# Plain float32 values and first scores, moved roundings, and other block widths of MLP 1, in an attention and two-MLP kernel

### Which function is being tuned?

```python
scores = scale * np.matmul(q, k.transpose(0, 1, 3, 2))
rel = pos[:, None] - pos[None, :]
is_global = pos[None, :] < n_global
is_local = (rel >= 0) & (rel < n_local)
dist = np.where(is_global & ~is_local, float(n_local), np.abs(rel))
scores = np.where(is_global | is_local, scores - slopes * dist, -1e9)
a = np.exp(scores - scores.max(-1)); a = a / (a.sum(-1) + 1e-9)
x = heads_side_by_side(a @ v)                    # 1536 x 512
h = x @ w_in;  x = np.maximum(0.01 * h, h) @ w_out                  # MLP 1
h = x @ w_in2                                                       # MLP 2
P = a[0] + a[1]*h + a[2]*h**2 + a[3]*h**3
Q = 1.0 + abs(b[0])*abs(h) + abs(b[1])*h**2
out = (P / (Q + 1e-6)) @ w_out2
```

### Which lines change?

- Values are no longer split: each key tile is one product of plain float32 values and plain float32 transposed probabilities, in place of three `float32r` products. The window of values comes ready from memory (two tiles of 128 rows a load, 512 KB for 256 KB), in a ring of three.
- The scores of the first eight pairs are one plain float32 product a head, with 64 rows of contraction. Their keys are still split for later tiles, with the high part on GpSimd; their queries are not split.
- In the steps with MLP 1 the roundings of keys and queries move from VectorE to ACT, and in the first 16 steps the rounding of `w_out` moves from ACT to VectorE.
- MLP 1 goes in blocks of 256, 384, 512 and 384 tokens. The 40 pairs go into steps 0 to 14 without every fourth (12 pairs), and steps 16 to 43.

```diff
-BLOCKS = ((0, 0, 256), (0, 256, 512), (0, 768, 512), (0, 1280, 256),
+BLOCKS = ((0, 0, 256), (0, 256, 384), (0, 640, 512), (0, 1152, 384),
           (1, 0, 512), (1, 512, 512), (1, 1024, 512))
...
-    OVER = PAIRS - FIRST
-    ACT_WEIGHTS = NF
-    ACT_KEYS = FIRST + 2
+
+    PAIR_STEPS = ([n for n in range(NF) if n % 4 != 3] + list(range(NF, 2 * NF + 12)))
+    OVER = PAIR_STEPS[-1] + 1
...
+    def pair_at(n):
+
+        return FIRST + PAIR_STEPS.index(n) if n in PAIR_STEPS else None
+
+    def low_parts(j):
+
+        return j + 1 if j < FIRST else FIRST + 2 * (j - FIRST + 1)
+
+    def s_place(j, h):
+
+        return (2 * (j % 2) + h, 0) if j < FIRST else (6, h * W)
 
     def p_bank(j):
-        return 3 + (j + 2) % 3 if j < FIRST else 7
+        return 4 + j % 3 if j < FIRST else 7
 
     def o_column(j):
...
-        values = sb("values", [P, B, 2, 2, 512], F32R)
-        pt_hi = sb("pt_hi", [P, 2, 512], F32R)
-        pt_lo = sb("pt_lo", [P, 2, 512], F32R)
+
+        values = sb("values", [P, VRING, 2, 512], F32)
+        pt = sb("pt", [P, 2, 512], F32)
...
+                last = j - QKRING
+                if last >= 0:
+                    sp.wait_ge(qk_lo_done, low_parts(last))
+                    if last < FIRST:
+                        sp.wait_ge(s_ready, 2 * last + 2)
                 sp.dma_start(qk_in[:, j % QKRING].rearrange("p a c -> p (a c)"), qk_tiles[b_, t, hp]
                              ).then_inc(qk_in_s[j % QKRING], 16)
 
             def load_values(i):
                 b_, t = tile_of(i)
-                if i >= 2:
-                    sp.wait_ge(v_lo_done, i - 1)
-                sp.dma_start(v_in[:, i % 2], v_rows[b_, P * t:P * t + P]).then_inc(v_in_s[i % 2], 16)
+                if i >= VRING:
+                    sp.wait_ge(o_ready, KD * (i - VRING + 1))
+                sp.dma_start(values[:, i % VRING].rearrange("p a c -> p (a c)"), v_windows[b_, t]
+                             ).then_inc(v_in_s[i % VRING], 16)
...
-            def split_values(i):
-                b_, t = tile_of(i)
-                hi, lo = values[:, b_, t % 2, 0], values[:, b_, t % 2, 1]
-                pool.wait_ge(v_in_s[i % 2], 16 * (i // 2 + 1))
-                if t >= 2:
-                    pool.wait_ge(o_ready, KD * (i - 1))
-                    pool.wait_ge(v_moved, values_moved(i - 2))
-                pool.tensor_scalar(hi, v_in[:, i % 2], 1.0, 1.0, ALU.mult, ALU.mult).then_inc(v_hi_done, 1)
-                pool.wait_ge(v_hi_done, i + 1)
-                pool.tensor_tensor(lo, v_in[:, i % 2], hi.bitcast(F32), ALU.subtract).then_inc(v_lo_done, 1)
-
-            def move_values(i):
-                if keeps_globals(i):
-                    b_, t = tile_of(i)
-                    src, dst = (values[0:NGLOB, b_, s].rearrange("p a c -> p (a c)") for s in ((t + 1) % 2, t % 2))
-                    pool.wait_ge(o_ready, KD * (i + 1))
-                    pool.tensor_scalar(dst, src.bitcast(F32), 1.0, 1.0, ALU.mult, ALU.mult).then_inc(v_moved, 1)
+            def high_keys(j):
+                b_, t, hp = pair(j)
+                pool.wait_ge(qk_in_s[j % QKRING], 16 * (j // QKRING + 1))
+                pool.tensor_scalar(keys[:, b_, hp, 0, :, t % 2 * P:t % 2 * P + P],
+                                   qk_in[:, j % QKRING, 0].rearrange("p (h c) -> p h c", h=2),
+                                   1.0, 1.0, ALU.mult, ALU.mult).then_inc(k_first_done, 1)
 
             def move_keys(j):
...
-                    if n + 1 >= ACT_WEIGHTS:
+                    if n + 1 >= NF:
                         high_w_in(n + 1)
                     low_w_in(n + 1)
                 if 0 <= n - 1 < STEPS:
-                    if n - 1 >= ACT_WEIGHTS:
+                    if n - 1 >= NF:
                         high_w_out(n - 1)
                     low_w_out(n - 1)
-                if attend and j % KD == 0 and j // KD - 1 >= 2:
-                    move_values(j // KD - 1)
-                if attend and j % KD == 2 and j // KD + 1 < NT:
-                    split_values(j // KD + 1)
-                if attend and j + 1 < PAIRS:
+                if j is not None and j + 1 < PAIRS:
                     move_keys(j + 1)
                     scale_p(j + 1)
...
-                split_values(0)
+                high_keys(0)
                 pool.wait_ge(setup, FIRST_TILE_DONE)
-                for h in range(H):
+                for h in range(2):
                     make_table(h, OWN_FIRST)
                 for j in range(FIRST + 1):
+                    for h in range(2 * j + 2, min(2 * j + 4, H)):
+                        make_table(h, OWN_FIRST)
                     move_keys(j)
                     scale_p(j)
-                    if j == 1:
-                        split_values(1)
+                    if j + 1 < FIRST:
+                        high_keys(j + 1)
...
-                pe.wait_ge(qk_lo_done, 2 * j + 2)
-                if keys_moved(j - 2 * KD) and t >= 2:
-                    pe.wait_ge(k_moved, keys_moved(j - 2 * KD))
-                if 3 <= j < FIRST:
-                    pe.wait_ge(max_done, 2 * (j - 3) + 2)
-                elif j > FIRST:
-                    pe.wait_ge(max_done, 2 * (j - 1) + 2)
+                if j < FIRST:
+                    pe.wait_ge(qk_in_s[j % QKRING], 16 * (j // QKRING + 1))
+                    if j >= 2:
+                        pe.wait_ge(max_done, 2 * (j - 2) + 2)
+                else:
+                    pe.wait_ge(qk_lo_done, low_parts(j))
+                    if t >= 2:
+                        pe.wait_ge(k_moved, keys_moved(j - 2 * KD))
+                    if j == FIRST:
+                        pe.wait_ge(x_lo_done, 2 * FIRST - 4)
+                    else:
+                        pe.wait_ge(max_done, 2 * (j - 1) + 2)
                 for h in range(2):
-                    dst = ps[:, s_bank(j), h * W:h * W + width(j)]
-                    query = queries[:, j % QRING, h * P:(h + 1) * P]
-                    for part in range(2):
-                        mm = pe.matmul(dst, query, keys[:, b_, hp, part, h, 0:width(j)],
-                                       start=part == 0, stop=part == 1)
+                    bank, at = s_place(j, h)
+                    dst = ps[:, bank, at:at + width(j)]
+                    if j < FIRST:
+                        r = slice(h * D, (h + 1) * D)
+                        k_, q_ = (qk_in[r, j % QKRING, x, h * P:(h + 1) * P] for x in range(2))
+                        mm = pe.matmul(dst, q_, k_, start=True, stop=True)
+                    else:
+                        query = queries[:, j % QRING, h * P:(h + 1) * P]
+                        for part in range(2):
+                            mm = pe.matmul(dst, query, keys[:, b_, hp, part, h, 0:width(j)],
+                                           start=part == 0, stop=part == 1)
                     mm.then_inc(s_ready, 1)
...
-                b_, t, hp = pair(j)
-                pe.wait_ge(v_lo_done, j // KD + 1)
-                if t >= 2:
-                    pe.wait_ge(v_moved, values_moved(j // KD - 2))
-                pe.wait_ge(pt_lo_done, j + 1)
+                i, hp = divmod(j, KD)
+                t = tile_of(i)[1]
+                pe.wait_ge(v_in_s[i % VRING], 16 * (i // VRING + 1))
+                pe.wait_ge(pt_done, j + 1)
                 dst = ps[:, p_bank(j), o_column(j):o_column(j) + W]
                 last = width(j) // P - 1
-                cols = slice(hp * P, (hp + 1) * P)
                 for s in range(last + 1):
-                    c = slice(2 * s * P, 2 * (s + 1) * P)
-                    v_hi, v_lo = values[:, b_, s, 0, cols], values[:, b_, s, 1, cols]
-                    pe.matmul(dst, v_hi, pt_hi[:, j % 2, c], start=s == 0, stop=False)
-                    pe.matmul(dst, v_lo, pt_hi[:, j % 2, c], start=False, stop=False)
-                    mm = pe.matmul(dst, v_hi, pt_lo[:, j % 2, c], start=False, stop=s == last)
+                    mm = pe.matmul(dst, values[:, i % VRING, int(s == t % 2), hp * P:(hp + 1) * P],
+                                   pt[:, j % 2, 2 * s * P:2 * (s + 1) * P], start=s == 0, stop=s == last)
                 mm.then_inc(o_ready, 1)
...
-            def split_p(j):
+            def copy_p(j):
                 act.wait_ge(pT_ready, j + 1)
                 if j >= 2:
                     act.wait_ge(o_ready, j - 1)
                 c = slice(0, 2 * width(j))
-                act.activation(pt_hi[:, j % 2, c], ps[:, p_bank(j), c], ACT.Copy).then_inc(pt_hi_done, 1)
+                act.activation(pt[:, j % 2, c], ps[:, p_bank(j), c], ACT.Copy).then_inc(pt_done, 1)
...
-                if n + 1 < ACT_WEIGHTS:
+                j = pair_at(n) if attend else None
+                if n + 1 < NF:
                     high_w_in(n + 1)
-                if 0 <= n - 1 < ACT_WEIGHTS:
-                    high_w_out(n - 1)
-                if attend and j < PAIRS:
-                    split_p(j)
+                if j is not None:
```

(129 more changed lines are left out.)

### Where does the old version spend its time?

The page is one execution under the profiler, slowest core; times in us unless marked ns, Lnnn a source line. Parts: engine busy times, 40 slices in busy tenths (PEclk is TensorE's granted clock), DMA queues, the critical chain, the costliest instruction groups (busy, mean ns, idle before and its releaser), DMA issues.

```text
span 686.6 us, 10373 instructions
## 1 busy us (share of the span) xinstructions
PE 634.1 (92%) x3320; PEld 539.5 (79%) x3320; DVE 520.5 (76%) x1112; ACT 374.5 (55%) x833; POOL 506.4 (74%) x614
## 2 busy tenths in 40 slices
PE   1778888799999999999999889999999999999996
PEld 1567777788888888887889778788888888888885
DVE  5988988899888888852223225988888888888885
ACT  2776566555444445442223225766677666676664
POOL 4577768778888787766679999867767767776762
PEclk9999999999999999999999999999999999999999
DMA  6235344434243343122234343322215322152201
GB/s 214 93 124 190 102 153 154 130 120 152 93 136 125 101 145 120 67 69 90 95 106 138 123 142 134 123 92 94 93 63 191 108 99 92 62 185 95 89 2 61
DMA packets 27134, 78.35 MB, mean 114 GB/s; under 512 B 3521, under 2 KB 3521, under 8 KB 27073
## 3 DMA queue, kind: packets, MB, share of 16 engines
q1 hardware_dynamic: 27072, 77.61, 33.1%
HBM read 74.45 MB, written 3.15 MB: 113 GB/s over the span
## 4 chain that ended last, share of the span: by engine, by line
PE 66%; DVE 16%; POOL 8%; ACT 5%; issue 4%; DMA 0%; DVEq 0%; SPq 0%; POOLq 0%; ACTq 0%
PE ps L581 30%; PE ps L554 30%; POOL wo_lo L407 3%; POOL wi_lo L397 3%; DVE keys L894 2%; DVE queries L909 2%; PE ps L509 2%; PE ps L495 2%; DVE queries L898 1%; ACT pt_hi L687 1%; ACT wi_hi L702 1%; POOL wi_hi L392 1%; DVE pt_lo L935 1%; POOL wo_hi L402 1%; DVE ps L967 1%
## 5 line engine op out<-in xcount | busy, mean ns | idle before, releaser
L554 PE MATMUL ps<-xT_hi,wi_hi 128*128 128x512 f32 (+1 forms) x448 | 166.4, 371 | 3.5 <-POOL wi_lo L397 2.9
L554 PE MATMUL ps<-xT_lo,wi_hi 128*128 128x512 f32 (+1 forms) x448 | 161.8, 361 | 0.0
L554 PE MATMUL ps<-xT_hi,wi_lo 128*128 128x512 f32 (+1 forms) x448 | 161.8, 361 | 0.0
L397 POOL TENSOR_TENSOR wi_lo<-w_raw,wi_hi 128x512 fp32r<-128x512 f32 x112 | 145.0, 1294 | 12.8 <-ACT wi_hi L702 4.7
L407 POOL TENSOR_TENSOR wo_lo<-w_raw,wo_hi 128x512 fp32r<-128x512 f32 x112 | 145.9, 1302 | 8.0
L756 ACT ACTIVATE g_hi<-ps 128x512 fp32r<-128x512 f32 (+1 forms) x112 | 60.5, 540 | 72.4 <-DVE ps L967 64.4
L554 PEld LDWEIGHTS ps<-xT_hi,wi_hi 128*128 128x128 f32 x448 | 85.5, 191 | 17.8 <-POOL wi_lo L397 5.1
L554 PEld LDWEIGHTS ps<-xT_hi,wi_lo 128*128 128x128 f32 x448 | 85.5, 191 | 12.7
L554 PEld LDWEIGHTS ps<-xT_lo,wi_hi 128*128 128x128 f32 x448 | 85.7, 191 | 11.9
L402 POOL TENSOR_SCALAR wo_hi<-w_raw 128x512 fp32r<-128x512 f32 x96 | 60.0, 625 | 43.0 <-PE ps L581 43.0
L392 POOL TENSOR_SCALAR wi_hi<-w_raw 128x512 fp32r<-128x512 f32 x96 | 59.6, 621 | 41.4 <-PE ps L554 41.4
(11 more groups left out here) (80 smaller groups left out, 1317.4 us busy)
## 6 DMA issues: line engine op xcount, KB each, us to landing
w_raw<-in_w_steps_dram SPq DMA_DIRECT2D x112, 512.0 KB, 3.3
arena<-in_qk_dram SPq DMA_DIRECT2D x48, 256.0 KB, 2.7
arena<-in_v_rows_dram SPq DMA_DIRECT2D x12, 256.0 KB, 3.0
out_dram<-arena SPq DMA_DIRECT2D x12, 256.0 KB, 2.1
counts<-in_n_global_dram SPq DMA_DIRECT2D x1, 1.0 KB, 2.2
counts<-in_n_local_dram SPq DMA_DIRECT2D x1, 1.0 KB, 2.9
coef<-in_moe_a_dram SPq DMA_DIRECT2D x1, 2.0 KB, 4.6
coef<-in_moe_b_dram SPq DMA_DIRECT2D x1, 1.0 KB, 5.3
```

The source lines that it names most:

```text
L397: pool.tensor_tensor(wi_lo[:, n % 2], w_raw[:, n % WRING, 0:512], wi_hi[:, n % 2].bitcast(F32), ALU.subtract).then_inc(wi_lo_done, 1)
L554: mm = pe.matmul(dst, ws[:, n % 2, sl], xs[:, kd, tok], start=kd == 0 and part == 0, stop=kd == KD - 1 and part == 2)
```

### How fast was the old version?

| | before |
|---|---|
| time, median of 3 runs | 689.78 us |
| the profiled execution's own time | 688.36 us |
| its span | 686.6 us |
| granted TensorE clock, mean | 0.994 |
| TensorE matmul busy | 634.1 us (92%), 3320 products |
| TensorE weight load busy | 539.5 us (79%) |
| VectorE (DVE) busy | 520.5 us (76%) |
| ScalarE (ACT) busy | 374.5 us (55%) |
| GpSimd (POOL) busy | 506.4 us (74%) |
| TensorE, share of the chain that ended last | 66% |
| VectorE, GpSimd and ACT in that chain | 16%, 8%, 5% |

### Faster or slower?

Faster: a run takes 3.8% less time than it did.

The kernel takes 663.02 us (median of 4 runs, 661.37 to 663.52) for 689.3 us before on the same chip, a ratio of 0.9615 (95% interval 0.9592 to 0.9637): 26 us faster. The profiled execution took 663.52 us, its span is 661.7 us.

What follows compares the result with a forecast made beforehand. TensorE was taken to set the end only in parts of MLP 1, VectorE filling block 0's steps and GpSimd setting the last block's. Terms -21, +6.5, +3.5, -14, -3 and +2 summed to -26: 664 us, range 654 to 674.

Steps and rivals of the forecast that it cites:

- The strongest way to the other side: Values' products: at 1.2 us each, 1.7 us more in each of 40 steps, about 730 us; slower had chance 0.03.
- Block 0: First 256 tokens of MLP 1: 12 attention steps of about 5.2 us and four bare ones, 77 us for 98, -21.
- the four bare steps: Block 0's steps without a pair: about 3.7 us each.
- Last block of MLP 1: At 384 tokens TensorE needs 4.1 us over GpSimd's 3.92; 13 GpSimd-bound steps give back 1.06 us each, -14.
- 384-token steps with pairs and block starts: MLP 1: block starts, and GpSimd near its limit in 384-token steps with pairs, about +2 us.
- Four pairs moved into later steps: Four attention pairs move into TensorE-bound steps, costing +6.5 us.
- plain values, +3.5: Two plain float32 products, estimated 0.85 us, replace six filling 0.72 us: +3.5 us over the TensorE-bound steps.
- The lower bound of 0.63 us: Values: two products of 256 take at least 0.63 us, as four plain float32 transposes of 128 columns did.
- First eight pairs: They lose 0.7 us of VectorE work each, half of it hidden behind the exponentials: -3 us.

### Why was the prediction right, and where it was not?

**Main cause.** The values in plain float32 are what made the kernel faster, directly and by what they allow. With them alone the kernel took 678.3 us, 0.981 of before. They take 0.69 us a pair off VectorE (the probabilities' remainder) and 0.83 us a step off GpSimd (splitting and moving values). The other widths on top brought it to 670.3 us (0.971), but alone they made the kernel slower, 695.9 us for 691.3. The remaining step to 0.9615, about 6 us, belongs to the rest of the change, and there the roundings have no part that can be seen in the total: with them put back where they were the ratio was 0.9605.

**The total and the range.** 664 us was forecast, 663.0 measured, within 654 to 674. The strongest way to the other side, 1.2 us for a plain float32 product of 256 columns, did not come: it took 0.43 us.

**Block 0 (the first 256 tokens of MLP 1), -21 forecast, -24.6 measured.** A step with a pair of attention fell from 6.13 to 5.22 us, as forecast (5.2). The term was mis-sized in the four bare steps, those without a pair: 3.7 us were taken, the chain shows 2.87, all TensorE. Four times the difference is 3.3 us, nearly the whole of what was missing.

**The reason given for it was wrong in part.** The prediction put the shorter step down to VectorE's own work: 0.69 us of the probabilities' remainder, and 1.0 and 0.60 us of roundings, off it. Leaving out the remainder alone (with the new widths in both) brought block 0 only from 98.0 to 94.9 us; with GpSimd's values' work gone too it was 86.6. The 1.6 us of roundings, moved to ACT, brought 0.8 us of block 0: 74.3 us with them on VectorE, 73.5 on ACT, and the next block gave that back (97.5 and 98.8 us). VectorE was 88% busy in block 0 before, yet its busy time was in part waiting: its 256-wide key copy took 0.28 us at best and 1.01 us in the median, and 37 of the 38 such copies ended 0.15 us after an instruction of GpSimd. A sum of VectorE's recorded durations therefore overstated what VectorE itself had to do, and GpSimd's work, which the prediction left out of block 0, counted. That the sum still came out is two errors against each other: too much for VectorE's work, too little for the bare steps and for GpSimd. To that extent the close total is luck.

**Last block of MLP 1, -14 forecast, -13.7 measured.** GpSimd needed 3.92 us a step and TensorE 2.86 at 256 tokens; at 384 TensorE needs 4.16 and sets the step. This mechanism held as forecast.

**384-token steps with pairs and block starts, +2 forecast, some +4 measured** (6.17 us a step, against 5.92 from three quarters of a 512-token step, 4.13, a pair, 1.62, and the longer products of the values, 0.17). The prediction took the widths as a gain of their own. They are not: without plain values the 384-token steps with a pair took 6.8 us, with GpSimd alone on the chain for most of them, and ate more than the last block gave back. The right total rested on the values' work being gone from GpSimd, which the prediction didn't say.

**Four pairs moved into later steps, +6.5, and plain values, +3.5.** The two float32 products took 0.86 us for the 0.72 of six (0.85 were forecast), and the 512-token step with a pair 7.29 for 7.12. The lower bound of 0.63 us given with this term rested on one run of four transposes; the same four took 0.44 us one step on. The size was a good estimate, not one that the bound carried. Blocks two and three together came to -7.5 us where 128 tokens less are -22: +14.5 for these two terms and the one on the 384-token steps, 12 forecast.

**First eight pairs, -3 forecast, -3.6 measured.** Plain values alone gave 1.0 of it; but this stage differed by 1.3 to 1.6 us between kernels with the same code there (43.0 and 41.7 us, 44.0 and 45.6 us), so neither the shares nor the agreement mean much.

**Not foreseen: +2.5 us in MLP 2**, 0.9 of it with the wider last products of MLP 1, about 1.6 from a lower granted clock in the last twelve products (0.77 for 0.93 in the mean of the end), which also came and went between other kernels.

**Left open.** The last 6 us belong to the plain first scores and to leaving every fourth step of block 0 bare, which were not tried apart. Two kernels differ in just these two: the one with plain values and new widths, and the kernel after with the roundings put back. Their profiles say that the placing is worth 4.3 us: block 0 took 86.6 and 74.3 us, the two blocks that take in the moved pairs 197.2 and 205.2. The first scores show no gain in their own stage (41.7 and 42.1 us, within its scatter). Another 2.4 us lie behind the last product of TensorE, where the last output transfers landed after 4.5 us in the one (the median of three) and 2.0 us in the other; what made that is open.

### What carries over to other kernels?

When two engines that share work are both near full, ask of each part of a change what it takes off each of them, and try the parts alone: a new tile width that is worth 8 us behind a lighter GpSimd cost 4.5 us before it. A narrower step has less TensorE time to hide a fixed load behind, so a width is chosen after the load of the other engines, not on its own. And moving an operation from a busy engine to another gains little when the busy engine then waits for its result at the same place (here 20.7 us in 110, and 663.0 us for 663.4): look for what stands ahead of the operation in the receiving engine's order. Before durations are added up to an engine's load, compare the least with the median of the same instruction: 0.28 and 1.01 us here.

### What did the hardware show that was not expected?

VectorE's copies from SBUF to SBUF stretched to just behind the end of what GpSimd was doing. In the kernel before, the timeline of both engines (start us, us, engine, line, operation):

```profile
93.38 1.29 POOL L407 TENSOR_TENSOR wo_lo<-w_raw,wo_hi 128x512 fp32r<-128x512 f32 x1
93.80 1.02 DVE L894 TENSOR_SCALAR keys<-arena 128x256 fp32r<-128x256 f32 x1
94.64 1.08 POOL L379 TENSOR_SCALAR values<-values 32x1024 fp32r<-32x1024 f32 x1
94.74 1.13 DVE L898 TENSOR_SCALAR queries<-arena 128x256 fp32r<-128x256 f32 x1
```

GpSimd's operation ends at 94.67 and the copy at 94.82 us; the next pair ends at 95.72 and 95.87. Both copies end 0.15 us after GpSimd, and so do 37 of VectorE's 38 key copies in that kernel; the one that doesn't is the shortest. They took between 0.28 and 1.41 us:

```profile
L894 DVE TENSOR_SCALAR keys<-arena x38: 283/1012/1407, 45.5 to 293.2; 128x256 fp32r<-128x256 f32 x38
```

On ACT, in the kernel after, the same copy took 0.40 to 0.44 us all 40 times, though GpSimd was as busy:

```profile
L668 ACT ACTIVATE keys<-arena x40: 399/403/442, 29.9 to 278.8; 128x256 fp32r<-128x256 f32 x40
```

The Trainium skill, "SBUF — State Buffer", Who interferes with whom, says that VectorE in a two-port mode and GpSimd take a shared pair of ports as an exclusive lock, so that the second one waits for the first. The trace agrees with the waiting, by the 0.15 us above; which mode the copies ran in no run here shows. The wait does not go away with the copies: in the kernel after the next instruction of VectorE, the keys' remainder, ran into it (0.42 us in the median before, 1.52 us in most steps of the second block after, each ending 0.28 us after GpSimd). It also means that VectorE's mean durations, like the 1.0 us that the prediction used, hold waiting for GpSimd, and that a new operation there can be cheaper than scaled from them: the 512-wide `w_out` copy, put at 1.1 us, took 0.42 us in the median.
